# Attention weights of two heads transposed as three blocks of 128 columns, and early weight loads moved from GpSimd to SyncE

## The edit

The two heads' 192 weights per row lie side by side, 384 columns. Before, each head had its columns transposed as 128 and 64. Now they are transposed as three blocks of 128: head 0's first 128 columns, head 1's last 128, and the middle one shared, with head 0's last 64 and head 1's first 64. The shared block's upper half meets rows 0 to 63 of one V tile for head 0, its lower half rows 64 to 127 of another V tile for head 1. The last V tile's lower half, zero before, now gets the sequence's first 64 rows by a transfer of its own, and the memsets of it and of PSUM go. In the expert loops, two steps' front products come first and then their shared ones. The three early weight groups, loaded whole by GpSimd before, are issued in quarters by SyncE over three experts.

```diff
-            pT = [sb(f"pT{i}", [P, 2, 2, P]) for i in range(2)]
+            pT = [sb(f"pT{i}", [P, 3, P]) for i in range(2)]
...
+                sp.dma_start(v_sb[b][QS:P, LAST_TILE, :], vs[0:QS, :]).then_inc(s_v[b], 16)
...
+            def early_quarter(e, u):
+
+                if u == 0:
+                    region_free()
+                sp.dma_start(early[:, bass.ds(e, 1), u, :].rearrange("p o n -> p (o n)"),
+                             m2w1[u].rearrange("(k p) n -> k p n", p=P)[e]).then_inc(s_pre, 16)
...
+                    if p + 1 == PASSES and not last:
+                        early_quarter(e, u)
...
-                    for n in range(EARLY):
-                        pool.dma_start(*group_load(n)).then_inc(s_ws[n], 16)
-                    pool.dma_start(phi_sb[:, :, :], phi.rearrange("(k p) s -> p k s", p=P)).then_inc(s_pre, 16)
...
-                ins = act.activation(pT[a % 2][:, :, 0, :], front, ACT.Copy)
+                ins = act.activation(pT[a % 2][:, 0:3:2, :], front, ACT.Copy)
                 if not is_first(p, a):
-                    ins = act.activation(pT[a % 2][0:QS, :, 1, :], rest, ACT.Copy)
+                    ins = act.activation(pT[a % 2][:, 1, :], rest, ACT.Copy)
...
-            dve.memset(banks[QS:P, 2:5, :], 0.0).then_inc(s_zrow, 1)
-            for b in range(4):
-                dve.memset(v_sb[b][QS:P, LAST_TILE, :], 0.0).then_inc(s_zrow, 1)
...
+                if not is_first(p, a):
+                    pe.transpose(rest, buf.rearrange("p h k -> p (h k)")[:, P:2 * P], ident[:, :])
                 for h in range(2):
-                    ins = pe.transpose(front[:, h, :], buf[:, h, 0:P], ident[:, :])
-                    if not is_first(p, a):
-                        ins = pe.transpose(rest[:, h, :], buf[:, h, P:BAND], ident[:, :])
+                    c0 = h * (BAND - P) if not is_first(p, a) else 0
+                    ins = pe.transpose(front[:, h, :], buf[:, h, c0:c0 + P], ident[:, :])
...
+                for j, (w, t) in enumerate(PLAN[p][a]):
+                    c0 = column(p, w, t) if lead else WIN * (a % 2) + QS * j
+                    for h in range(2):
+                        ins = pe.matmul(ps_o[h * DH:(h + 1) * DH, c0:c0 + QS],
+                                        v_sb[buf_of(p, n, w)][:, t - 2 + h, h * DH:(h + 1) * DH],
+                                        pT[a % 2][:, 2 * h, QS * j:QS * j + QS],
+                                        start=clear and j == 0, stop=False, skip_group_check=True)
+                return ins
+
+            def attend_rest(p, n, a, lead):
+
+                ps_o = out_bank(n, a) if lead else PAIR_OUT
+                for j, (w, t) in enumerate(PLAN[p][a]):
+                    c0 = column(p, w, t) if lead else WIN * (a % 2) + QS * j
+                    for h in range(2):
+                        rows = slice(h * DH, (h + 1) * DH)
+                        ins = pe.matmul(ps_o[rows, c0:c0 + QS],
+                                        v_sb[buf_of(p, n, w)][rows, t if h == 0 else (t - 3) % (LAST_TILE + 1), h * DH:(h + 1) * DH],
+                                        pT[a % 2][rows, 1, QS * j:QS * j + QS],
+                                        start=False, stop=True, skip_group_check=True)
...
+            def attend_pair(steps):
+                for p, n, a in steps:
+                    copied(n, a, False)
+                for i, s_ in enumerate(steps):
+                    attend_front(*s_, False, i == 0)
+                for p, n, a in steps:
+                    if not is_first(p, a):
+                        ins = attend_rest(p, n, a, False)
+                if steps:
+                    ins.then_inc(s_pv, 2)
...
-            pe.wait_ge(s_zrow, 5)
```

More of the change, by code:

```diff
@@ L198, in build @@
         slot_logit = sb("slot_logit", [P, 4, 1024])
-        slot_early = [sb(f"slot_early{i}", [P, 4, 1024]) for i in range(EARLY)]
+        early = sb("early", [P, EARLY, 4, 1024])
+        slot_early = [early[:, i, :, :] for i in range(EARLY)]
         phi_sb = sb("phi_sb", [P, KD, NS])
@@ L229, in build @@
         s_zero = sem("s_zero")
-        s_zrow = sem("s_zrow")
         s_pin = sem("s_pin")
@@ L398, in transposed @@
             if lead:
-                both = bank[2 + a % 2].rearrange("p (h k q) -> p h k q", h=2, k=2)
-                return both[:, :, 0, :], both[0:QS, :, 1, :]
-            return banks[:, 3:5, 2 * BAND:2 * BAND + WIN], bank[5][0:QS, 2 * WIN:4 * WIN].rearrange("p (h q) -> p h q", h=2)
+                both = bank[2 + a % 2].rearrange("p (h q) -> p h q", h=4)
+                return both[:, 0:3:2, :], both[:, 1, :]
+            return banks[:, 3:5, 2 * BAND:2 * BAND + WIN], bank[5][:, 2 * WIN:3 * WIN]
         def pair_tokens(p, n, a):
@@ L618, in attention_loads, with region_free @@
                 qk_load(p, n, 1)
+            def region_free():
+                sp.wait_ge(s_td, PASSES * KD * (ATT // 2) + DVE_MORE)
+                sp.wait_ge(s_pv, FROM + PASSES * STEPS)
+                sp.wait_ge(s_norm, FROM + PASSES * STEPS)
+                sp.wait_ge(s_oc, FROM + PASSES * STEPS)
+                sp.wait_ge(s_xlod, x_split_before(PASSES)[1])
+                sp.wait_ge(s_xlop, x_split_before(PASSES)[2])
+            def early_quarter(e, u):
[3 more added lines that the diff above has]
+                             m2w1[u].rearrange("(k p) n -> k p n", p=P)[e]).then_inc(s_pre, 16)
             def expert(p, e, last):
@@ L632, in _ @@
                     expert(p, e, False)
+                if p + 1 == PASSES:
+                    sp.dma_start(phi_sb[:, :, :], phi.rearrange("(k p) s -> p k s", p=P)).then_inc(s_pre, 16)
                 expert(p, E - 1, True)
@@ L1146, in pT_copy @@
                 dve.wait_ge(s_pv, FROM + place(n, a) - 1)
[L1147 to L1150, removed]
+                if lead and not is_first(p, a):
+                    dve.tensor_copy(pT[a % 2][:, :, :],
+                                    bank[2 + a % 2][:, 0:3 * P].rearrange("p (h q) -> p h q", h=3)).then_inc(s_td, 1)
                     return
                 front, rest = transposed(a, lead)
-                ins = dve.tensor_copy(pT[a % 2][:, :, 0, :], front)
-                if m == 2:
-                    ins = dve.tensor_copy(pT[a % 2][0:QS, :, 1, :], rest)
+                ins = dve.tensor_copy(pT[a % 2][:, 0:3:2, :], front)
+                if not is_first(p, a):
+                    ins = dve.tensor_copy(pT[a % 2][:, 1, :], rest)
                 ins.then_inc(s_td, 1)
@@ L1424, in transposes, with attend_front @@
                 (front, rest), buf = transposed(a, lead), pr_of(n, a, lead)
+                if not is_first(p, a):
+                    pe.transpose(rest, buf.rearrange("p h k -> p (h k)")[:, P:2 * P], ident[:, :])
                 for h in range(2):
-                    ins = pe.transpose(front[:, h, :], buf[:, h, 0:P], ident[:, :])
-                    if not is_first(p, a):
-                        ins = pe.transpose(rest[:, h, :], buf[:, h, P:BAND], ident[:, :])
+                    c0 = h * (BAND - P) if not is_first(p, a) else 0
+                    ins = pe.transpose(front[:, h, :], buf[:, h, c0:c0 + P], ident[:, :])
                 ins.then_inc(s_tp, 1)
[L1431 to L1435, removed]
+            def attend_front(p, n, a, lead, clear):
                 for w, at in ((0, 0), (1, FIRST_B[p])):
                     if a == at:
[L1438 to L1441, removed]
+                        pe.wait_ge(s_v[buf_of(p, n, w)], 64 * loads_of(p, n, w))
+                ps_o = out_bank(n, a) if lead else PAIR_OUT
                 if is_first(p, a):
@@ L1446, in attend @@
                         ins = pe.matmul(ps_o[h * DH:(h + 1) * DH, c0:c0 + P],
[L1447 to L1457, removed]
@@ L1458, in attend @@
-                ins.then_inc(s_pv, 1)
+                                        v_sb[buf_of(p, n, w)][:, 0, h * DH:(h + 1) * DH], pT[a % 2][:, 2 * h, :],
+                                        start=clear, stop=True, skip_group_check=True)
+                    return ins
[6 more added lines that the diff above has]
+                                        start=clear and j == 0, stop=False, skip_group_check=True)
@@ new lines, in attend @@
+            def attend(p, n, a):
+                copied(n, a, True)
+                if a % OUT_STEPS == 0:
+                    pe.wait_ge(s_oc, FROM + out_steps(max(out_use(n, a) - 1, 0)))
+                ins = attend_front(p, n, a, True, True)
+                if not is_first(p, a):
+                    ins = attend_rest(p, n, a, True)
+                ins.then_inc(s_pv, 1)
+            def attend_pair(steps):
[4 more added lines that the diff above has]
+                for p, n, a in steps:
+                    if not is_first(p, a):
+                        ins = attend_rest(p, n, a, False)
+                if steps:
+                    ins.then_inc(s_pv, 2)
@@ L1539, in expert @@
                         t = len(PIECES) * u + k
```

(14 more changed lines are left out.)

## The computation

```python
def _attn_ref(q, k, v):
    B, H, S, D = q.shape                      # 4, 8, 576, 64
    scores = 1.0 / np.sqrt(D) * np.matmul(q, k.transpose(0, 1, 3, 2))
    rel = pos[:, None] - pos[None, :]
    bias = slopes[:, None, None] * (-np.abs(rel).astype(np.float32))[None, :, :]
    mask = (rel >= 0) & (rel < 128)
    scores = np.where(mask, scores + bias[None], -1000000000.0)
    attn = np.exp(scores - np.max(scores, axis=-1, keepdims=True))
    attn = attn / (np.sum(attn, axis=-1, keepdims=True) + 1e-09)
    return np.matmul(attn, v)

def _moe_ref(x, domain_probs, w1, w2):        # x 2304x512, w1 4x512x1024, w2 4x1024x512
    p = domain_probs / (domain_probs.sum(-1, keepdims=True) + 1e-09)
    for e in range(4):
        out += p[:, e:e + 1] * (np.maximum(x @ w1[e], 0.0) @ w2[e])
    return out

def _moe2_ref(x, phi, w1, w2):                # phi 512x32, w1 8x512x1024, w2 8x1024x512
    logits = x @ phi
    d = softmax(logits, axis=0)
    slot_input = (d.T @ x).reshape(8, 4, 512)
    for e in range(8):
        slot_out[e] = np.maximum(slot_input[e] @ w1[e], 0.0) @ w2[e]
    return softmax(logits, axis=1) @ slot_out.reshape(32, 512)
```

## Baseline

| | |
|---|---|
| median of 3 runs | 961.9 us (960.55 to 964.07) |
| the profiled execution's own time | 964.84 us |
| its span | 963.0 us |
| TensorE busy | 937.7 us (97%) |
| VectorE busy | 574.8 us (60%) |
| ScalarE busy | 458.0 us (48%) |
| GpSimd busy | 630.7 us (65%) |
| mean granted TensorE clock | 0.994 |
| the chain that ended last: TensorE, GpSimd, issue, VectorE | 82%, 7%, 5%, 2% |
| TensorE busy, 0 to 30 us and 30 to 60 us | 26.67 us, 25.82 us |
| TensorE busy, 400 to 600 us | 200.00 us |
| TensorE busy, 640 to 680 us | 38.58 us |
| DMA share in the first 30 us | 0.94 |

### Profiler output for the unedited kernel

One profiled execution on the slowest core, in us unless ns is written; L12 is line 12 of the kernel. 1 busy time (PEld: TensorE's weight loads), 2 busy tenths in 40 slices (PEclk: granted clock), 3 DMA queues, 4 the chain that ended last, 5 costly groups with the idle time before them and its releaser, 6 DMA issues.

```text
span 963.0 us, 18512 instructions
## 1 busy us (share of the span) xinstructions
PE 937.7 (97%) x6059; PEld 788.2 (82%) x6059; DVE 574.8 (60%) x1116; ACT 458.0 (48%) x1024; POOL 630.7 (65%) x564
## 2 busy tenths in 40 slices
PE   8899999999999999999999999999999999999995
PEld 5577888888888888888888888988898989897532
DVE  6767665565565685565665665766565555655602
ACT  5754554554554674554554554654443444433312
POOL 5867667766769886666667679897766666651000
PEclk9999999999999999999999999999999999999998
DMA  9814224224223233233232221246121212147896
GB/s 284 254 36 137 67 66 138 67 73 130 67 87 118 68 95 111 68 105 99 67 116 87 67 88 44 88 144 251 46 87 44 87 44 87 45 146 281 338 397 236
DMA packets 86419, 116.90 MB, mean 121 GB/s; under 512 B 6224, under 2 KB 56912, under 8 KB 86368
## 3 DMA queue, kind: packets, MB, share of 16 engines
q1 hardware_dynamic: 84752, 109.89, 35.0%
q0 software_dynamic: 1616, 6.36, 1.7%
HBM read 111.51 MB, written 4.72 MB: 121 GB/s over the span
## 4 chain that ended last, share of the span: by engine, by line
PE 82%; POOL 7%; issue 5%; DVE 2%; ACT 1%; POOLq 0%; DVEq 0%; ACTq 0%
PE banks L1530 38%; PE banks L1511 32%; PE banks L1454 2%; PE banks L1399 2%; PE banks L1694 2%; POOL h_lo L754 1%; PE banks L1667 1%; PE banks L1426 1%; POOL ws_lo L734 1%; POOL pr L703 1%; PE banks L1428 1%; PE banks L1592 1%; POOL xt L764 1%; POOL w_lo L734 1%; PE banks L1707 1%
## 5 line engine op out<-in xcount | busy, mean ns | idle before, releaser
L1210 DVE SCALAR_TENSOR_TENSOR acc<-banks,prob,acc 128x512 f32<-128x512 f32 x288 | 215.4, 748 | 202.4 <-PE banks L1530 201.9
L1530 PE MATMUL banks<-w_hi,h_hi 128*128 128x512 f32 x576 | 228.8, 397 | 1.1 <-POOL h_lo L754 1.1
L1530 PE MATMUL banks<-w_hi,h_lo 128*128 128x512 f32 x576 | 228.4, 397 | 0.0
L1530 PE MATMUL banks<-w_lo,h_hi 128*128 128x512 f32 x576 | 227.1, 394 | 0.0
L754 POOL TENSOR_TENSOR h_lo<-c,h_hi 128x384 fp32r<-128x384 f32 x141 | 154.7, 1112 | 102.0 <-ACT c L957 101.9
L734 POOL TENSOR_TENSOR ws_lo<-w_sum,ws_hi 128x1024 fp32r<-128x1024 f32 x47 | 113.6, 2417 | 60.1 <-ACT ws_hi L931 60.1
L955 ACT ACTIVATE h_hi<-c 128x384 fp32r<-128x384 f32 x141 | 73.3, 520 | 152.9 <-PE banks L1530 83.1
L1511 PE MATMUL banks<-xT_hi,ws_hi 128*128 128x384 f32 x376 | 125.9, 335 | 1.3 <-DVE u L1197 1.3
L1530 PEld LDWEIGHTS banks<-w_hi,h_lo 128*128 128x128 f32 x576 | 108.0, 187 | 23.4
L1511 PE MATMUL banks<-xT_lo,ws_hi 128*128 128x384 f32 x376 | 126.4, 336 | 0.0
L1511 PE MATMUL banks<-xT_hi,ws_lo 128*128 128x384 f32 x376 | 126.0, 335 | 0.0
(11 more groups left out here) (194 smaller groups left out, 1557.8 us busy)
## 6 DMA issues: line engine op xcount, KB each, us to landing
w_raw<-w SPq DMA_DIRECT2D x96, 512.0 KB, 4.1
slot_w<-m2w SPq DMA_DIRECT2D x4, 2048.0 KB, 11.7
slot_early<-m2w POOLq DMA_DIRECT2D x3, 2048.0 KB, 13.5
slot_early<-m2w SPq DMA_DIRECT2D x3, 2048.0 KB, 12.3
v_a<-v_n SPq DMA_DIRECT2D x20, 256.0 KB, 5.6
v_b<-v_n SPq DMA_DIRECT2D x20, 256.0 KB, 4.5
q_a<-q_t SPq DMA_DIRECT2D x10, 288.0 KB, 4.7
k_a<-k_t SPq DMA_DIRECT2D x10, 288.0 KB, 5.8
```

Of the source, the lines that this page charges most:

```text
L1210: dve.scalar_tensor_tensor(acc[:, tile, :], ps_y[tt % 2][:, :], prob[:, tile, bass.ds(e, 1)], acc[:, tile, :], ALU.mult, ALU.add).then_inc ...
L1530: ins = pe.matmul(ps_y[tt % 2][:, :], hh[:, f, tt * P:(tt + 1) * P], wp[u % 2][:, f, :], start=m == 0, stop=m == 3 * FT - 1)
```

## Timing with the edit

The edit saved 0.58% of the run time.

The changed kernel takes 956.86 us (median of 6 runs, 955.44 to 958.94) against 961.8 us (median of 6 runs, 960.55 to 964.07): 4.9 us less. The ratio is 0.9942, 95% interval 0.9924 to 0.996. The profiled execution took 958.94 us with a span of 957.2 us, against 963.0 us before. TensorE is busy for 932.4 us (937.7 before), VectorE for 563.7 us (574.8 before).

What follows compares the result with a forecast made beforehand. TensorE was taken as the bound where the change acts most, busy 200.00 of 200 us between 400 and 600 us. Terms: 4.1 - 1 + 1.5 + 0.5 - 0.5 + 1 = 5.6 us, 961.9 to 956.3 us, range 951.5 to 960.8.

Steps and rivals of the forecast that it cites:

- the transpose taken away in the expert loops: Expert loops: four transposes become three in 37 steps, 0.11 us each, 4.1 us saved.
- The products with V: Expert loops: a step pair stays within 0.1 us of 1.08 us; likelier 1 us lost through changed tile shape.
- The early loads: Early slot loads moved from GpSimd to SyncE over three experts: most of 1.1 us waiting for h_lo removed, 1 us gained.
- The lead: First 60 us: 19 steps with one transpose less and a smaller VectorE copy, 2.1 us, of which 1.5 counted.
- the price of the fourth V transfer: Start, near the DMA limit: each V load's extra transfer takes about half a microsecond of SyncE issue; 0.5 us lost.
- if TensorE or VectorE sets the pace there: First 60 us: condition under which one transpose less and the smaller copy are worth 0.11 us a step.
- the memsets' 0.5 us: Start: dropped memsets free VectorE for 2.0 us, but only 0.6 us of TensorE's wait is theirs; 0.5 us gained.
- The prediction's case for a slower kernel: K load delayed 2 us, tile-shape switches 0.3 us a step, 17 us in 56 steps; near 970 us; slower chance 0.07.

## Afterwards

### Why the prediction was right, and in which terms it was not

The prediction was 956.3 us (951.5 to 960.8) and faster; 956.86 us was measured against 961.8 us.

**The main cause is the transpose taken away in the expert loops.** With the change, the stretch of the loops with attention, from the last of the 48 expert matmuls behind the lead to the last product of weights with V, fell from 526.2 to 522.5 us, 3.7 us. With a fourth transpose put back into the changed kernel, its result unread and all else kept, that stretch took 526.2 us again. 37 steps are in it, so a transpose costs 0.10 us where TensorE is the bound. The prediction took 0.11 us from the distance of two starts in the timeline, 4.1 us in all. What made this work is the choice of the distance: the duration in the same rows is 0.27 us and the busy time of the group divided by its count 0.25 us, which would have given some 10 us. The Trainium skill, page "TensorE: Matmul & The Clock Gate", section "Part 4: PE-mode transpose", gives about 275 ns for a 128x128 bf16 transpose in one kernel; the trace, with float32, has the same duration (0.27 us), but in a full stream the next one starts after 0.11 us, and that is what one of them costs.

**The products with V cost nothing more.** The prediction charged them 1 us for the change between products over 128 rows and over 64 rows, a price that no row had shown. The kernel with the fourth transpose put back keeps the regrouped products and takes the old time to 0.1 us, so the term is zero. The timeline has the pair of steps at 1.02 us, where it was 1.08 us. Halving the rows brings no gain either: the weight load over 128 rows took 138 ns and that over 64 rows 135 ns in the changed kernel, as in the view by source line:

```profile
L1454 PEld LDWEIGHTS banks<-pT,v_b x176: 132/138/138, 94.0 to 590.1; 128*64 128x64 f32 x176
...
L1467 PEld LDWEIGHTS banks<-pT,v_b x176: 129/135/135, 94.6 to 590.7; 64*64 64x64 f32 x176
```

**The early loads gave 1.8 us, not 1, by being spread.** The prediction counted the 1.1 us that TensorE waits for GpSimd's h_lo, and named the move to SyncE and the spreading over three experts together. In the kernel before, GpSimd issues three groups of 2 MB at 641.9 us; the DMA share is 1.03 from 650 to 660 us (the view's measure can exceed 1); and the experts' weight load that SyncE issues at 652.77 us, which takes 4.1 us at the median, ends ScalarE's wait only at 663.34 us. In the timeline of the kernel before:

```profile
663.34 1.06 ACT L928 ACTIVATE w_hi<-w_raw 128x1024 fp32r<-128x1024 f32 x1 [7.18 <-DMA w_raw<-w]
...
665.42 0.44 PE L1511 MATMUL banks<-xT_hi,w_hi 128*128 128x384 f32 x1 [0.67 <-DVE h_lo L1202]
...
673.25 0.50 PE L1530 MATMUL banks<-w_hi,h_hi 128*128 128x512 f32 x1 [0.60 <-POOL h_lo L754]
```

What TensorE waits for by name is h_lo; what is late is a transfer. Two more kernels bear this out. With the quarters alone in the kernel before, the rest of the loops (from the last product with V to the second mixture) fell from 288.2 to 286.4 us and the kernel took 959.91 us against 961.62 us. With the same 6 MB still at once but issued by SyncE, GpSimd was free of it and the stretch grew to 293.0 us, the kernel to 967.0 us. These two kernels issue from the same engine; spreading the loads over three experts is the difference, 6.6 us between one profile of each and 7.1 us between the medians (5.3 us between the fastest runs). That the burst hurts across two queues as well fits the Trainium skill, page "DMA: Bandwidth & Descriptors", section "Issuing engines are not separate DMA queues": transfers of all engines run on the same 16 DMA engines and interleave. The trace agrees: a burst from GpSimd's queue made a load of SyncE's queue last about 10 us (652.77 to 663.34) in place of 4.1 us. Whether quarters issued by GpSimd would do as well as by SyncE was not tried, so the move of the issue may still have a small part in the 1.8 us.

**The lead gave less than counted.** The prediction counted 1.5 us for 19 steps with a transpose less and a smaller copy on VectorE (the copy did fall, from 683 to 553 ns), 0.5 us for the memsets, and 0.5 us lost to the extra V transfers, 1.5 us in all. Measured are 0.8 us between the two profiles, of which the 48 expert matmuls behind the lead lose 0.5 us again, and 0.9 us between two kernels in which a weight load was moved so that no K load came late near 43 us. Three steps failed, each in part.

The first is the price of the fourth V transfer. The prediction feared that the extra issues delay the K load of the second round, and put 0.5 us on it. It was issued 2.9 us later, at 17.27 us in place of 14.39 us, and TensorE waited 1.07 us for it until 23.57 us (0.68 us with the weight load moved). The changed kernel was 1.0 us ahead by 22 us, had nothing of it left behind that wait, and was 0.55 us ahead again at 39 us (products with V at 39.08 and 39.63 us). With the fourth transfer left out the K load was issued at 14.36 us, the wait was gone and the lead took 54.7 us in place of 55.8 us, though the kernel's median, 957.3 us against 956.9 us, does not show the gain.

The second is the condition "if TensorE or VectorE sets the pace there". From 39 us to the end of the lead the chain of waits runs over GpSimd, 1.7 us a step before and after, so that a transpose less is not seen in it. The third is the memsets' 0.5 us: the first scores wait for the first K load instead, and start 0.08 us earlier.

**The sum came out near in part by luck.** The loops gave 3.7 us where 4.1 - 1 were counted, the early loads 1.8 us where 1 was, and lead and 48 matmuls together 0.3 us where 1.5 was: the misses cancel. The prediction's case for a slower kernel does not add up either: 17 us for switches of tile shape and 2 us for the K load on top of 956.3 us give some 975 us, not 970.

**What stays open.** A single comparison can't tell effects below 2 us in the lead. Its length varied between 54.4 and 57.7 us in three kernels with the same lead, with the wait for a K load (1.5 to 3.0 us) and with the half clock behind it. With the fourth transpose back, 6.0 us came back between the medians, 3.7 us of it in the loops and 1.6 us in the profiled lead; that the rest of it is this variation is likely, since the fastest runs are only 4.0 us apart, but not proved.

### What to carry to other kernels

In a stretch where TensorE is busy all the time, price an instruction by the distance between starts in the timeline, count how many lie in that stretch, and expect nothing from the same instruction elsewhere before the chain of waits there has been read: 37 transposes paid 3.7 us in the loops, and what 19 more won in the lead was lost to a K load that the same change had delayed, or hidden behind GpSimd. An added small transfer costs its place in the queue as well: look for what is issued behind it. Spread a large prefetch over the loop that it shares with small, urgent loads: against quarters spread over three experts, 6 MB at once cost 1.8 us on GpSimd's queue, issued behind a pair of weight loads, and 6.6 us on the queue of the urgent loads themselves, issued ahead of a pair. Which of the two, queue or moment, made the difference was not tried. Compare kernels stretch by stretch at fixed instructions; three of five stretches here repeat within 0.2 us, which shows effects that the medians of whole runs barely hold.

### What the hardware did that was not expected

- A transfer's issue can hold SyncE for long behind many other loads: 4.96 us for one 512 KB load at 34.69 us in the kernel before (DMA share 0.99 from 36 to 38 us, but 0.10 from 38 to 40 us), 2.52 us for the same one in the changed kernel, and 7.36 us for one at 639.12 us where SyncE had issued the 6 MB at once, against 0.37 us in the loops. The loads behind it in program order wait with it.
- A stall of TensorE in the lead came with a half granted clock. In the changed kernel it waited 2.13 us until 44.66 us; the window behind it has the level of 1.2 GHz, and the full clock is back by 52 us. Where the wait was removed the clock stayed at 1.00. The windows show start, end, length, busy time and instructions of TensorE, its weight loads, VectorE, ScalarE and GpSimd, granted clock, DMA share and GB/s:

```profile
40.00:44.00 4.00, 2.32 (x25) 1.21 (x17) 2.14 (x11) 3.73 (x16) 4.00 (x5) 0.94 0.94 309
44.00:48.00 4.00, 3.34 (x35) 2.03 (x35) 1.28 (x6) 1.53 (x5) 2.55 (x5) 0.50 1.11 333
48.00:52.00 4.00, 4.00 (x52) 2.74 (x48) 3.26 (x12) 1.38 (x6) 1.93 (x3) 0.71 0.32 78
```
